# Second heads' result blocks swapped, step 0's first half reordered, zero products in its waits, visits respaced

**Trace summary.** One profiled execution on the slowest core, in us unless ns is written; L12 is line 12 of the kernel. 1 busy time (PEld: TensorE's weight loads), 2 busy tenths in 40 slices (PEclk: granted clock), 3 DMA queues, 4 the chain that ended last, 5 costly groups with the idle time before them and its releaser, 6 DMA issues.

```text
span 990.7 us, 23706 instructions
## 1 busy us (share of the span) xinstructions
PE 955.2 (96%) x10696; PEld 805.2 (81%) x10696; DVE 605.2 (61%) x918; ACT 287.8 (29%) x567; POOL 52.7 (5%) x38
## 2 busy tenths in 40 slices
PE   5889988999999999999999999999999999999998
PEld 4878987878888888888888888888888888888886
DVE  6586966874886488467736996544544445445443
ACT  5545234133313522242323222221222122212211
POOL 0000000000000000000001872000000000000000
PEclk9999999999999999999999999999999999999999
DMA  5663044015103400510003332010010010000000
GB/s 165 205 186 110 3 121 133 2 48 159 49 2 106 116 34 3 166 54 34 3 2 131 109 96 80 1 44 21 1 64 1 1 64 1 32 1 1 33 0 32
DMA packets 18741, 59.75 MB, mean 60 GB/s; under 512 B 2417, under 2 KB 2673, under 8 KB 18641
## 3 DMA queue, kind: packets, MB, share of 16 engines
q1 hardware_dynamic: 18640, 58.25, 19.0%
HBM read 48.80 MB, written 9.44 MB: 59 GB/s over the span
## 4 chain that ended last, share of the span: by engine, by line
PE 83%; DVE 11%; issue 3%; ACT 2%; DMA 1%; SPq 0%; DVEq 0%; ACTq 0%
PE banks L914 36%; PE banks L899 35%; PE banks L790 6%; PE banks L837 2%; DVE pos L672 2%; DVE gh L676 2%; PE banks L818 1%; DVE gl L683 1%; PE banks L851 1%; PE banks L805 1%; DVE A L595 1%; DVE W L580 1%; PE banks L861 1%; DVE K L560 1%; DMA W<-in_w_dram 1%
## 5 line engine op out<-in xcount | busy, mean ns | idle before, releaser
L914 PE MATMUL banks<-gh,wsp 128*128 128x512 f32 (+1 forms) x1248 | 398.2, 377 | 0.6 <-DVE y2T L712 0.3
L914 PEld LDWEIGHTS banks<-gh,wsp 128*128 128x128 f32 x1248 | 230.6, 188 | 43.5 <-DVE gl L683 0.9
L914 PE MATMUL banks<-gl,wsp 128*128 128x512 f32 (+1 forms) x624 | 232.9, 373 | 0.0
L899 PE MATMUL banks<-xh_even,wsp 128*128 128x512 f32 (+1 forms) x672 | 206.3, 368 | 1.7 <-ACT xh_even L449 1.7
L899 PE MATMUL banks<-xh_odd,wsp 128*128 128x512 f32 x576 | 195.0, 393 | 0.6 <-issue 0.6
L688 DVE SCALAR_TENSOR_TENSOR pos<-pos,banks 128x512 f32<-128x512 f32 x96 | 66.0, 688 | 175.2 <-ACT pos L480 175.2
L672 DVE SCALAR_TENSOR_TENSOR pos<-neg,minus_slopes,pos 128x512 f32<-128x512 f32 (+1 forms) x112 | 86.8, 775 | 105.2 <-ACT pos L472 104.9
L480 ACT ACTIVATE pos<-banks,three 128x512 f32<-128x512 f32 x96 | 66.3, 691 | 283.9 <-PE banks L899 283.9
L899 PEld LDWEIGHTS banks<-xh_even,wsp 128*128 128x128 f32 x672 | 124.5, 193 | 21.7 <-ACT xh_even L449 2.0
L914 PEld LDWEIGHTS banks<-gl,wsp 128*128 128x128 f32 x624 | 117.6, 189 | 19.7
L899 PEld LDWEIGHTS banks<-xh_odd,wsp 128*128 128x128 f32 x576 | 108.1, 188 | 23.7 <-ACT xh_odd L449 0.8
(11 more groups left out here) (64 smaller groups left out, 656.8 us busy)
## 6 DMA issues: line engine op xcount, KB each, us to landing
stage<-in_w_dram SPq DMA_DIRECT2D x32, 384.0 KB, 3.4
K<-in_k_dram SPq DMA_DIRECT2D x12, 448.0 KB, 3.9
R<-in_r_dram SPq DMA_DIRECT2D x12, 448.0 KB, 6.3
W<-in_w_dram SPq DMA_DIRECT2D x12, 448.0 KB, 4.6
KU<-in_k_dram SPq DMA_DIRECT2D x11, 448.0 KB, 3.8
A<-in_r_dram SPq DMA_DIRECT2D x11, 448.0 KB, 5.2
V<-in_v_dram SPq DMA_DIRECT2D x12, 384.0 KB, 6.3
xin<-x_dram SPq DMA_DIRECT2D x6, 768.0 KB, 5.7
```

Of the source, the lines that this page charges most:

```text
L899: last = nc.tensor.matmul(psum[i % HR][:, 0:n], w_[a][:, k_ * 128:(k_ + 1) * 128], x_[b][:, k_, to:to + n], start=(k_ == 0 and j == 0), st ...
L914: last = nc.tensor.matmul(psum[YBANK + window][:, 0:n], w_[a][:, window * 128:(window + 1) * 128], g_[b], start=(f == 0 and j == 0), stop= ...
```

**Old kernel.**

| what | us |
|---|---|
| median of three runs (992.55 to 996.04) | 992.69 |
| the profiled execution: its time / its span | 992.98 / 990.7 |
| busy in the span: TensorE / VectorE / ScalarE | 955.2 / 605.2 / 287.8 |
| TensorE busy in 0 to 10, 10 to 20, 20 to 30, 30 to 40 | 1.99, 7.95, 8.33, 7.29 |
| TensorE busy in 60 to 70, 80 to 90 | 6.89, 8.07 |
| TensorE busy in 200 to 300, 300 to 400, 400 to 500 | 98.64, 99.50, 99.50 |
| TensorE busy in 600 to 990 | 386.46 |

**Task.**

```python
for t in range(S):
    cur = np.einsum('bhd,bhe->bhde', u[None] * kt, vt)
    y[:, :, t] = np.einsum('bhd,bhde->bhe', rt, state + cur)
    state = wt[:, :, :, None] * state + np.einsum('bhd,bhe->bhde', kt, vt)
...
h = x @ w_in
g = np.maximum(h, 0.0) + alpha * np.minimum(h, 0.0)   # first MLP
x = g @ w_out
...
h = x @ w_in                                          # second MLP
g = h * np.clip(h + 3.0, 0.0, 6.0) / 6.0
out = g @ w_out
```

**Change tried.**

- `results`: block b of head a = 1 is written to rows 64(b^a) of its bank, so head 1's two blocks swap halves. The copies to `Yt` put them back, in three instructions in place of two.
- Prologue, TensorE: `idle` multiplies zeros of one 512-column buffer, which GpSimd sets first, ahead of a visit and ahead of the first hidden tile, by the column counts in `IDLE`.
- Prologue, other engines: VectorE takes the last K scaling ahead of a mask, only the odd pairs' half of the last R scaling, the copy of level 5's scores (two instructions in place of ScalarE's four) and the second heads' results; ScalarE copies the first state. The rounding and the remainders of the first weight tiles stand elsewhere.
- `hidden`: all three hi-hi products come first, and `xl` is waited for only ahead of the products that read it.
- Slots of the visits are moved by one or two.

```diff
@@ -28,9 +28,11 @@
...
     PROLOGUE = FIRST[0]
-    AT_FIRST = (0, 4, 7, 10, 13, 15, 17, 18, 20, 22)
-    AT_SECOND = (-8, -7, 0, 5, 9, 12, 14, 15, 16, 17, 19, 21, 23, 25, 25)
-    AT_STEP = (-5, -4, 0, 5, 8, 10, 12, 14, 15, 16, 18, 19, 21, 23, 25)
+    IDLE = (1792, 0, 0, 512, 256, 256, 0, 256, 0, 384, 512)
+    AT_FIRST = (0, 4, 7, 10, 13, 14, 15, 16, 18, 20)
+    AT_SECOND = (-8, -6, 0, 4, 8, 11, 13, 14, 15, 16, 19, 21, 23, 25, 26)
+    AT_STEP = (-5, -4, 0, 5, 7, 10, 12, 14, 15, 16, 18, 19, 21, 23, 25)
@@ -57,7 +59,7 @@
...
-    U_AT = {N: (9, 8, 12) if N == 0 else (10, 11, 13) for N in range(NC - 1)}
+    U_AT = {N: (9, 8, 12) if N == 0 else (11, 11, 13) for N in range(NC - 1)}
@@ -66,8 +68,10 @@
...
+    Y_BLOCKS = ((0, C, 0, 0), (1, TB, TB, 0), (1, TB, 0, TB))
@@ -89,7 +93,7 @@
...
         loaded_u, loaded_masks, loaded_eye, loaded_alpha = (sem(f"loaded_{n}") for n in ("u", "masks", "eye", "alpha"))
-        zeros_ready = sem("zeros_ready")
+        zeros_ready, idle_ready = sem("zeros_ready"), sem("idle_ready")
         first_ready, ku_ready, ru_ready = sem("first_ready"), sem("ku_ready"), sem("ru_ready")
@@ -162,7 +166,7 @@
...
                 return 6, 7
-            return ((6, 7), (0, 1), (2, 3), (4, 5))[FIRST[0].index(x) % 4]
+            return ((0, 1), (6, 7), (2, 3), (4, 5))[FIRST[0].index(x) % 4]
@@ -203,6 +207,9 @@
...
+        def outer_products(x, c=0):
+            return [psum[bank][0:PP, 0:8 * D].rearrange("p (q d) -> p q d", q=8) for bank in pair_banks(c, x)]
@@ -217,7 +224,7 @@
...
             elif kind == "y":
-                engine.wait_ge(yt_ready, 4 * c + 2 * (g + 1))
+                engine.wait_ge(yt_ready, 6 * c + 3 * (g + 1))
             else:
@@ -351,6 +358,7 @@
...
             def _(pool):
+                nc.gpsimd.memset(gl[:, 0].bitcast(f32), 0.0).then_inc(idle_ready, 1)
                 nc.gpsimd.memset(S[:], 0.0)
@@ -413,7 +421,6 @@
@@ -437,9 +444,9 @@
...
                         act.wait_ge(x_filled, 2 * c + g)
-                    for a in range(2):
-                        dst = Yt[:].rearrange("p n k i -> p n (k i)").rearrange("p n (a e) -> p n a e", a=2)[:, :, a]
-                        src = psum[pair_banks(c, x)[a]][:, 0:8 * D].rearrange("p (n e) -> p n e", n=2)
+                    for a, n, rows, to in Y_BLOCKS[:1] if is_first(c, x[2]) else Y_BLOCKS:
+                        dst = Yt[to:to + n].rearrange("p n k i -> p n (k i)").rearrange("p n (a e) -> p n a e", a=2)[:, :, a]
+                        src = psum[pair_banks(c, x)[a]][rows:rows + n, 0:8 * D].rearrange("p (n e) -> p n e", n=2)
                         nc.scalar.copy(dst, src).then_inc(yt_ready, 1)
@@ -505,17 +512,18 @@
...
                         split_hi(l // 2 - 1)
-                for x in PROLOGUE[LV:LV + 1] + PROLOGUE[LV - 1:LV] + PROLOGUE[LV + 1:]:
-                    after(0, x)
-                    if x[0] == "L":
-                        split_hi(2)
-                    if x[0] == "y":
-                        split_hi(3)
+                split_hi(2)
+                copy_kk(0, PROLOGUE[LV])
+                act.wait_ge(kv_filled, 1)
+                nc.scalar.copy(s_group(1, 0), outer_products(PROLOGUE[LV + 1])[0]).then_inc(s_added, 1)
+                copy_y(0, PROLOGUE[LV + 2])
+                copy_x(0, PROLOGUE[LV + 3])
+                split_hi(3)
                 make_ku(0, (1,))
+                activate(0)
                 make_ru(0, 1)
+                activate(1)
                 split_hi(4)
-                activate(0)
-                activate(1)
                 for N in range(len(UNITS)):
@@ -571,8 +579,11 @@
...
                         dve.wait_ge(r_up, leveled(c, l - 1, g))
-                    by = last_tokens(l, gs)[0].to_broadcast(list(high.shape))
-                    nc.vector.tensor_tensor(to, high, by, ALU.mult).then_inc(r_up, len(gs))
+                    by = last_tokens(l, gs)[0]
+                    if c == 0 and l == LV - 1:
+                        high, to, by = high[:, 1::2], to[:, 1::2], by[:, 1::2]
+                    nc.vector.tensor_tensor(to, high, by.to_broadcast(list(high.shape)), ALU.mult).then_inc(r_up, len(gs))
@@ -615,15 +626,15 @@
...
                     g = x[2][0]
-                    bank = pair_banks(c, x)
-                    kv = [psum[bank[b]][0:PP, 0:8 * D].rearrange("p (q d) -> p q d", q=8) for b in range(2)]
+                    kv = outer_products(x, c)
                     dve.wait_ge(kv_filled, 2 * c + g + 1)
...
                         if n == 0:
-                            nc.vector.tensor_copy(new, kv[0]).then_inc(s_added, 1)
+                            if g:
+                                nc.vector.tensor_copy(new, kv[0]).then_inc(s_added, 1)
                             continue
@@ -636,6 +647,24 @@
...
+                def low_first(x):
+                    dve.wait_ge(scored, scored_at(0, LV - 1, 0))
+                    dve.wait_ge(masked, masked_at(0, LV - 3, 0))
+                    at = pair_banks(0, x)[0]
+                    for b in range(2):
+                        rows = slice(TB * b, TB * b + 32)
+                        src = banks[rows, at * 512:(at + 2) * 512].rearrange("p (a c) -> p a c", a=2)[:, :, 0:8 * 32]
+                        nc.vector.tensor_copy(A[rows, 0:8, :, 32:64].rearrange("p q a j -> p a q j"),
+                                              src.rearrange("p a (q j) -> p a q j", q=8)).then_inc(low_copied, 2)
+                def copy_second(x):
+                    dve.wait_ge(st_filled, 1)
+                    for a, n, rows, to in Y_BLOCKS[1:]:
+                        dst = Yt[to:to + n].rearrange("p n k i -> p n (k i)").rearrange("p n (a e) -> p n a e", a=2)[:, :, a]
+                        src = psum[pair_banks(0, x)[a]][rows:rows + n, 0:8 * D].rearrange("p (n e) -> p n e", n=2)
+                        nc.vector.tensor_copy(dst, src).then_inc(yt_ready, 1)
@@ -700,6 +729,8 @@
...
                         split_lo(f + 5)
+                    if N == 0 and f == -NT and i == 1:
+                        split_lo(3)
                     if i < NT * N1:
@@ -720,16 +751,23 @@
...
                 dve.wait_ge(loaded_masks, 16)
-                for x in PROLOGUE[:LV - 1]:
+                for x in PROLOGUE[:LV - 3]:
                     next_level(0, x[1] + 1, (0,))
                     mask(0, x)
+                next_level(0, LV - 2, (0,))
+                next_k(0, LV - 1, (0,))
+                mask(0, PROLOGUE[LV - 3])
+                next_r(0, LV - 1, (0,))
+                low_first(PROLOGUE[LV - 1])
+                next_w(0, LV - 1, (0,))
+                dve.wait_ge(low_copied, low_at(0, 0))
+                mask(0, PROLOGUE[LV - 2])
                 split_lo(0)
+                next_state(0, PROLOGUE[LV + 1])
                 split_lo(1)
-                for x in PROLOGUE[LV:]:
-                    after(0, x)
-                    if x[0] == "kv":
-                        split_lo(2)
-                        split_lo(3)
+                copy_second(PROLOGUE[LV + 2])
+                split_lo(2)
+                low_x(0, PROLOGUE[LV + 3])
                 dve.wait_ge(loaded_alpha, 16)
@@ -759,6 +797,13 @@
...
+                def idle(columns, bank):
+                    zeros = gl[:, 0].bitcast(f32)
+                    for at in range(0, columns, U):
+                        n = min(U, columns - at)
+                        nc.tensor.matmul(psum[bank][:, 0:n], zeros[:, 0:128], zeros[:, 0:n], start=True, stop=True)
@@ -827,8 +872,10 @@
...
                     def to(p, a, b):
-                        return psum[at[a]][TB * b:TB * (b + 1), p * D:(p + 1) * D]
+                        rows = TB * (b ^ a)
+                        return psum[at[a]][rows:rows + TB, p * D:(p + 1) * D]
@@ -854,7 +901,7 @@
...
                     g = x[2][0]
-                    pe.wait_ge(yt_ready, 4 * c + 2 * (g + 1))
+                    pe.wait_ge(yt_ready, 6 * c + 3 * (g + 1))
                     at = pair_banks(c, x)
@@ -863,6 +910,8 @@
...
                     bank_free(c, x)
+                    if is_first(c, x[2]):
+                        idle(IDLE[FIRST[0].index(x)], pair_banks(c, x)[0])
                     if x[0] == "L":
@@ -883,10 +932,8 @@
...
                         pe.wait_ge(xh_ready, 4 * c + 2 * (gs[-1] + 1))
-                        pe.wait_ge(xl_ready, 4 * c + 2 * (gs[-1] + 1))
                     elif f == 0:
                         pe.wait_ge(x2h_ready, c + 1)
-                        pe.wait_ge(x2l_ready, c + 1)
                     if N in (0, N1):
@@ -894,8 +941,12 @@
...
                     x_ = {"hi": xh[c % 2], "lo": xl[c % 2]}
-                    for k_ in range(KW):
-                        for j, (a, b) in enumerate(parts):
+                    for j, (a, b) in enumerate((("hi", "hi"), ("lo", "hi"), ("hi", "lo"))):
+                        if f == 0 and b == "lo" and N < N1:
+                            pe.wait_ge(xl_ready, 4 * c + 2 * (gs[-1] + 1))
```

(6 more changed lines are left out.)

**After the run.** The kernel now needs 1.2% less time.

The kernel after takes 982.66 us (median of four runs, 978.99 to 983.45), the kernel before 993.0 us beside it; the ratio is 0.9878 with a 95% interval of 0.9852 to 0.9905. The two medians lie 10.3 us apart; the ratio, which is not that of the two medians, would make it 12.1 us (993.0 x 0.0122). The profiled execution took 982.79 us with a span of 980.6 us.

What follows compares the result with a forecast made beforehand. TensorE was taken to set the pace from 160 to 600 us, and one dependent chain through all engines up to 35.7 us. 992.7 - 9.8 (steady stretch) - 8.5 (prologue) gave about 974 us, range 966 to 983.

Steps and rivals of the forecast that it cites:

- The term of 9.8 us for the steady stretch: Results visits: with swapped rows the V products use four quadrants, 2.09 to 1.2 us, eleven visits, 9.8 us.
- The feared loss in the state's products: Results visits: state's products slow by what V products gain; with fillers delaying work and visits waiting on VectorE, 998 us.
- if they lift the clock and hold it: Prologue: zeros raise TensorE's clock; product stretches and first hidden tiles lose four tenths, 4.7 us, two transposes perhaps 1.
- 9.5 us counted for the prologue: Prologue: gain from the raised clock, four quadrants and reordered work together, before 1 us possibly lost again.
- late weight tiles: Prologue: 1 us of the gain may be lost to weight tiles whose DMA hardly moves earlier.
- the reordered work and the four quadrants: Prologue: V products' quadrants 0.8 us; shared copies, earlier last K scaling and later wait for x's low half 3 us.
- clock stays low, 980 us: Prologue: if the zeros do not raise TensorE's clock there, the kernel takes 980 us; no chance of its own given.

Runs made afterwards that it cites:

- the clock held: Kernel after plus products of zeros ahead of levels 1, 2, 4 and 5 of step 0's second half: 979.42 us, ratio 0.9835.
- more zeros: Kernel after plus 384 and 256 columns of zeros ahead of levels 1 and 2 of the prologue: 984.58 us, ratio 0.9885.

**Why the prediction was right in the steady stretch and too high in the prologue.**

**The main cause is the swap of the second heads' blocks, as forecast.** In each results visit the products with V (32, which show as 64 instruction entries, with tiles of 64 rows by 64 columns) ran on two quadrants of the array, since row half and column half were always the same; with head 1's blocks in the other half they use all four. They went from 2.09 to 1.19 us per visit and from 26.6 to 13.9 us in all. With only the swap taken out of the changed kernel it took 990.84 us in place of 982.66, and the V products took 25.0 us again. That is 8.2 us by the medians, of 10.3 for the whole change, and 7.6 by the ratios to the kernel before, of 12.1. The Trainium skill, page "TensorEngine Tiling (Array Packing)", section "Key Properties", says that different tiles can load weights and multiply in parallel; the trace agrees, with 64 instruction entries in 1.19 us on four tiles and in 2.09 on two.

**The term of 9.8 us for the steady stretch was somewhat high.** It took 0.89 us for each of eleven results visits. The 0.89 was right to 0.03 us (1.85 to 0.93 us from first to last start). But eleven visits were counted as if TensorE set the pace in all. Three of them lie in the first two units (passes of 16 weight tiles through the MLP), where TensorE waits for the others anyway. The other eight lie in units 2 to 5. In the traces, the kernel with the swap gained 0.15 us in unit 1 on the same kernel without it, though two shortened visits lie there, and 1.83, 1.86, 1.80 and 1.80 us in units 2 to 5: 7.3 us, where 8 x 0.92 is 7.4. The moved slots took a little back: against the kernel before, units 3 and 4 gave 1.4 us each, and 1.8 each with the old slots put back.

**The feared loss in the state's products did not come.** Their new order puts two neighbours into one column half. They took 13.7 us in all with the swap and 13.8 in the same kernel without it.

**The step that failed is "if they lift the clock and hold it", 5.7 of the 9.5 us counted for the prologue** (4.7 for its products and 1 for its transposes; 1 of the 9.5 was given up again to late weight tiles). The zeros lifted the clock and did not hold it. At 7.67 us 64 score entries took 1.16 us (1.99 in the same kernel without zeros), at 11.86 us 1.94 again: the granted clock was 0.50, the 1.2 GHz level, from 10.6 to 24.3 us, after TensorE had worked for 1.00 of the 2 us from 8 to 10. In that state a fill of zeros lasts 1.2 to 2.1 us, longer than the wait that it is to fill (1.00 and 0.82 us in the kernel without zeros), and delays the scores behind it. So the first results visit started at 26.44 us with the zeros and at 25.18 without. What the zeros gave, they gave behind it, when the clock was high again for the first hidden tiles. The lead (how much earlier a product starts than the same one in the kernel before) was 4.7 us at the end of the first MLP tile, where 9.5 were forecast; without any zeros it was 2.15 there, in one execution of each. By that the clock's part was some 2.5 us where 5.7 were forecast, and that of the reordered work and the four quadrants 2.15 where 3.8 were. The kernel without zeros still took 984.07 us, no different from 982.66.

**And most of what the prologue won did not pass through unit 0.** This was missing from the sum: it took a gain at the head of the chain for a gain at the end. At the end of the sixth tile of unit 0 (tile 5) the lead of the changed kernel was -0.75 us. Two things stand between.

- VectorE and ScalarE. From 43 to 61 us VectorE is busy for 16.9 of 18 us in the kernel before, and sets the pace. The first, third and fourth K scaling of step 0's second half, from VectorE's timeline of the kernel before (start us, us, line, instruction):

```profile
43.76 0.69 DVE L560 TENSOR_TENSOR K<-K,W 112x512 f32<-112x512 f32 x1
...
55.02 0.68 DVE L560 TENSOR_TENSOR K<-K,W 112x512 f32<-112x512 f32 x1
...
61.04 0.68 DVE L560 TENSOR_TENSOR K<-K,W 112x512 f32<-112x512 f32 x1
```

and of the kernel after:

```profile
41.54 0.69 DVE L568 TENSOR_TENSOR K<-K,W 112x512 f32<-112x512 f32 x1
...
53.39 0.69 DVE L568 TENSOR_TENSOR K<-K,W 112x512 f32<-112x512 f32 x1 [0.54 <-PE banks L835]
...
60.13 0.69 DVE L568 TENSOR_TENSOR K<-K,W 112x512 f32<-112x512 f32 x1 [0.24 <-PE banks L835]
```

VectorE was 2.22 us ahead (43.76 - 41.54) when TensorE was 4.7 us ahead. The same 2.5 us lie between the two leads in all five traces of kernels with zeros (2.45 to 2.47). From 31.6 to 40 us the chain of waits runs mostly through ScalarE: there it has the two sets of u products (K and R of the second half times the reference's u) with 2.4 us (1.20 and 1.21), which in the kernel before stood beside the slow first hidden products and not in the chain. That these are the lost 2.5 us fits, and was not tried by a run. In the three traces whose clock stayed high between the tiles, TensorE's lead at tile 5 is VectorE's at these scalings: 1.35 us for both with the swap alone, 0.88 without zeros, 0.80 with the clock held.

- The clock again. At the third and fourth scaling VectorE's lead itself falls to 1.63 and 0.91 us: it now waits for scores made at 1.2 GHz (64 entries in 1.89 us at 51.45). The seven profiled executions, of the changed kernel, of five that differ from it in one part and of the swap alone, line up: between tiles 3 and 5 the lead fell by 0.25, 0.85 and 0.88 us where the clock stayed high, by 2.32, 2.32 and 2.35 where it was low for 3.4 us, and by 3.84 in the kernel after, where it was low for 6.8. With zeros laid into TensorE's waits between these tiles the clock stayed at 1.00, and the kernel took 979.42 us (978.37 to 979.94), with a lead of 0.80 us at tile 5 and of 12.87 at the end, where the changed kernel has 10.05. One of the four runs of the changed kernel itself had a mean granted clock of 0.991 in place of 0.984 to 0.986, and took 978.99 us in place of 982.5 to 983.5. The intervals of the two ratios (0.9789 to 0.9881 and 0.9852 to 0.9905) still overlap, so some 3 us are what the traces show, and the medians point the same way without proving it. A stand of 0.82 us near 67 us that nothing in the profile explains was also missing there, so not all of it need be the clock.

The Trainium skill, page "TensorE: Matmul & The Clock Gate", section "HAM oscillation — how this bites in real kernels", describes a clock that falls back in waits between short bursts of products. The trace agrees in kind: low behind a wait of 1.93 us at 51.45 us. The trace doesn't tell which wait does it: in the kernel with no zeros as long a wait (1.93 us, up to 52.8 us) was followed by no low stretch.

**The chances and the range held.** Faster was given 0.94, and 982.66 us lies at the upper edge of 966 to 983. The case "clock stays low, 980 us" came nearest: it took off the clock's 5.7 us and not the loss in unit 0, so that its number came near is partly luck. What stays open: the exact worth of the reordered first half. All but the swap brought 4.6 us by the ratio, but 1.6 in the one trace, and moving the slots back made no difference that was measured (982.23 us). Also open is why runs of the kernel before spread from 991.4 to 1002.7 us at mean granted clocks of 0.991 to 0.998; the clock does not explain that.

**What to carry to other kernels.**

When small products run on parts of the array, list row half and column half of neighbouring instructions; if they use only two of four tiles, move the output rows of one operand and put them back in the copy that leaves PSUM anyway. A gain at the head of a dependent chain is worth only what the next engine that sets the pace lets through: read the start times of its instructions, not those of the engine that got faster. Fills that are to raise TensorE's clock have to be priced at the low clock as well, and the clock has to be looked up in every stretch that follows, since it can fall again 27 us later, as here, and take the gain back.

**What the runs showed of the hardware.**

- The granted clock reads 1.00 up to the first low stretch even where products take 1.7 times as long (1.99 us for 64 entries at 7.75 us in the kernel before, 1.16 at 42.37). The start of a span has to be judged by durations.
- After zeros that kept TensorE busy from 1.31 to 7.48 us the next 64 entries took 1.16 us. The clock fell at 10.6 us, after 1.00 us of work between 8 and 10 us, and rose at 24.3 us, after 12.00 us of work between 12 and 24 us.
- The low stretches differed between executions of nearly the same code. In the prologue the clock was low for 6.8 us with the old slots, for 13.7 in the changed kernel, for 17.1 with the swap undone and with the clock held later, though these four issue the same prologue but for the output rows of one. The lead at the first result tile went with it: 6.21, 4.69, 2.94 and 3.27 us. A single trace of such a stretch says little about the worth of an edit in it.
- TensorE stood still for 1.32 us inside an outer product (one trace), and near 67 us for 3.05 us in the kernel before, 3.33 with the swap alone, 3.74 without zeros, 2.21 with the old slots, 1.23 with more zeros and 0.82 and 0.95 us in the kernel after and without the swap, with nothing that the profile shows to wait for. In the three longest VectorE and ScalarE stood too for most of it, and DMA was busy at shares of 0.56, 0.74 and 0.81. The cause was not tried. Every comparison of leads behind 70 us has the difference of these stands in it.
